# A fused local-attention and gated-MLP kernel: the order of up blocks and down products on TensorE

### What is the reference?

```python
w = exp(weight_gen - max(weight_gen, -1)); w = w / (sum(w, -1) + 1e-9)
y[b, s, h, :] = sum over k of w[b, s, h, k] * x_pad[b, s + k, h, :]
g = y @ w_gate
out = (g * sigmoid(g) * (y @ w_val)) @ w_out
```

### What was edited?

The table of runs is new: after the change the up blocks of slots 2 and 3, 4 and 5, 6 and 7, 9 and 10, and 11 and 0 (of the next group) follow each other directly, and the down products that stood between them come after the second one. In a run of two halves, `down` now goes through the token-tile positions outermost, so that both halves do position 0 before either does position 1. The number of instructions of each kind in a group, and their sizes, are unchanged.

```diff
-RUNS_IN_SLOT = [(((-4, 1), (-3, 0)), ((-3, 1), (-2, 0))), (((-2, 1), (-1, 0)), ((-1, 1),)), (), (((0, 0),),)] + [
-    (((k, 1), (k + 1, 0)),) for k in range(8)]
+RUNS_IN_SLOT = [
+    (((-4, 1), (-3, 0)), ((-3, 1), (-2, 0))),
+    (((-2, 1), (-1, 0)), ((-1, 1),)),
+    (),
+    (((0, 0),), ((0, 1),)),
+    (),
+    (((1, 0),), ((1, 1), (2, 0)), ((2, 1),)),
+    (),
+    (((3, 0),), ((3, 1), (4, 0)), ((4, 1),)),
+    (((5, 0),), ((5, 1), (6, 0))),
+    (),
+    (((6, 1), (7, 0)), ((7, 1), (8, 0))),
+    (),
+]
 LAST_RUNS = (((8, 1), (9, 0)), ((9, 1), (10, 0)), ((10, 1), (11, 0)), ((11, 1),))
...
             def down(run):
 
-                for n, j, half, first in run:
-                    down_waits(n, j, half, first)
-                    opens = (j, half) == (0, 0)
-                    for i in range(2):
+
+
+                for i in range(2):
+                    for n, j, half, first in run:
+                        if i == 0:
+                            down_waits(n, j, half, first)
+                        opens = (j, half) == (0, 0)
                         for low in (False, True) if opens else (True, False):
                             down_pass(n, j, half, i, low, enters=low != opens, leaves=low == opens)
```

### What does the profiler show before the change?

The page is one execution under the profiler, slowest core; times in us unless marked ns, Lnnn a source line. Parts: engine busy times, 40 slices in busy tenths (PEclk is TensorE's granted clock), DMA queues, the critical chain, the costliest instruction groups (busy, mean ns, idle before and its releaser), DMA issues.

```text
span 1296.5 us, 33469 instructions
## 1 busy us (share of the span) xinstructions
PE 1269.5 (98%) x13467; PEld 1116.4 (86%) x13467; DVE 976.6 (75%) x1403; ACT 643.5 (50%) x1133; POOL 7.1 (1%) x20
## 2 busy tenths in 40 slices
PE   5999999999999999999999999999999999999998
PEld 3888888889888888898888889888888988888887
DVE  7988777777787777777788777887778777777743
ACT  5544546444555446444455444555454454544552
POOL 2000000000000000000000000000000000000000
PEclk9999999999999999999999999999999999999999
DMA  9111001110001110111100011101011100110000
GB/s 273 73 44 44 13 32 44 44 44 29 30 32 44 44 45 14 34 43 44 45 22 35 32 45 44 44 14 43 33 44 44 45 14 32 44 44 13 14 14 13
DMA packets 13256, 53.46 MB, mean 41 GB/s; under 512 B 1327, under 2 KB 4527, under 8 KB 12974
## 3 DMA queue, kind: packets, MB, share of 16 engines
q1 hardware_dynamic: 13102, 51.25, 11.7%
HBM read 38.66 MB, written 12.58 MB: 40 GB/s over the span
## 4 chain that ended last, share of the span: by engine, by line
PE 93%; DVE 1%; issue 1%; ACT 0%; DVEq 0%
PE ps L407 58%; PE ps L461 32%; PE ps L408 2%; DVE hid L749 1%; PE ps L378 1%; ACT silu L590 0%; DVE stat L723 0%; DVE out_sb L708 0%; ACT out_half L580 0%; DVE hid_lo L701 0%; DVE attn_main L681 0%; DVE stat L727 0%; DVE attn_tail L682 0%; DVE stat L725 0%; DVEq L748 0%
## 5 line engine op out<-in xcount | busy, mean ns | idle before, releaser
L590 ACT ACTIVATE silu<-ps 128x512 f32<-128x512 f32 x384 | 230.0, 599 | 605.8 <-PE ps L407 605.7
L749 DVE TENSOR_TENSOR hid<-ps,silu 128x512 f32<-128x512 f32 x384 | 264.7, 689 | 293.3 <-PE ps L408 217.8
L461 PE MATMUL ps<-down_w,hid_hi 64*128 64x384 f32 x3072 | 469.3, 356 | 0.0
L461 PE MATMUL ps<-down_w,hid_lo 64*128 64x192 f32 x3072 | 396.6, 252 | 0.0
L461 PEld LDWEIGHTS ps<-down_w,hid_lo 64*128 64x128 f32 x3072 | 296.5, 187 | 15.3
L461 PEld LDWEIGHTS ps<-down_w,hid_hi 64*128 64x128 f32 x3072 | 292.8, 184 | 11.5
L701 DVE TENSOR_TENSOR hid_lo<-hid,hid_hi 128x512 fp32r<-128x512 f32 x384 | 261.9, 682 | 0.1
L573 ACT CAST hid_hi<-hid 128x512 fp32r<-128x512 f32 x384 | 235.2, 613 | 2.0 <-DVE hid L749 1.9
L670 DVE TENSOR_TENSOR prod<-slab,probs 128x768 f32<-128x768 f32 x192 | 182.9, 953 | 7.2 <-POOL slab L356 3.1
L407 PE MATMUL ps<-xt_hi,up_hi 64*128 64x512 f32 x384 | 155.3, 404 | 8.2 <-DVE hid L749 6.9
L408 PE MATMUL ps<-xt_hi,up_hi 64*128 64x512 f32 x384 | 155.3, 405 | 0.0
(11 more groups left out here) (86 smaller groups left out, 2658.4 us busy)
## 6 DMA issues: line engine op xcount, KB each, us to landing
slab<-in_x SPq DMA_DIRECT2D x30, 960.0 KB, 4.6
out<-out_sb SPq DMA_DIRECT2D x32, 384.0 KB, 2.4
probs<-in_weight_gen SPq DMA_DIRECT2D x1, 3136.0 KB, 18.8
up_raw<-in_moe_w_gate SPq DMA_DIRECT2D x4, 288.0 KB, 10.5
down_raw<-in_moe_w_out SPq DMA_DIRECT2D x1, 1152.0 KB, 9.4
slab<-in_x SPq DMA_DIRECT2D x1, 840.0 KB
up_raw<-in_moe_w_val SPq DMA_DIRECT2D x4, 192.0 KB, 11.0
slab<-in_x SPq DMA_DIRECT2D x1, 504.0 KB, 5.2
```

The lines of the kernel that those rows point to most:

```text
L461: last = nc.tensor.matmul(down_ps[:, t, 0:width], part[rows, t * P:(t + 1) * P], down_w[rows, j, 0:width], start=enters and (j, half) == ( ...
L590: nc.scalar.activation(silu[j % 2][:], gate_ps[bank(par, j)], ACT.Silu).then_inc(silu_done, 1)
L749: nc.vector.tensor_tensor(hid[j % RING][:], value_ps[bank(par, j)], silu[j % 2][:], ALU.mult).then_inc(hid_done, 1)
```

### What were the times without the change?

| what | value |
|---|---|
| median of three runs | 1299.39 us (1297.65 to 1299.45) |
| the profiled execution: its time, its span | 1298.32 us, 1296.5 us |
| VectorE, ScalarE busy | 976.6 us (75%), 643.5 us (50%) |
| granted TensorE clock, mean | 0.999 |
| chain that ended last | PE 93%, of it up blocks (L407, L408) 60%, down products (L461) 32% |
| one up block among down products, from 604.29 to 606.36 us | 2.07 us |
| two up blocks back to back, from 625.99 to 630.08 us | 4.09 us |
| four pairs of down passes, from 603.15 to 604.29 us | 1.14 us |
| eight pairs of down passes in slot 0, from 619.78 to 622.13 us | 2.35 us |

### What was predicted before the run?

TensorE, busy 98% of the span, was taken to bound the kernel. Waits, slot 9, coupled up blocks and input copies summed to about -0.1 us a group, -3 us over 32 groups: 1296.5 us, range 1286 to 1305 us.

### What happened to the run time?

New time over old: 1.0112, so slower.

| | before | after |
|---|---|---|
| median | 1299.29 us (6 runs, 1297.65 to 1300.69) | 1313.35 us (6 runs, 1311.51 to 1316.58) |
| the profiled execution: its time, its span | 1298.32, 1296.5 us | 1312.23, 1310.5 us |

The change makes the kernel slower: ratio 1.0112, with a 95% interval of 1.0102 to 1.0123. The time lies outside the range and on the side that had a chance of 0.24.

The account below looks back on a forecast made before the run.

Parts of the forecast that it names:

- the side that had a chance of 0.24: The outcome that the change makes the kernel slower; faster had 0.44, same 0.32.
- The wait: Half 1 right behind half 0 of its slot loses 0.07 us; two a group before, four after, net +0.15 us.
- the sum: All terms of a group added: about -0.1 us a group, over 32 groups -3 us.
- Turns are free: In `down`, taking token tiles in turns saves nothing by itself: the high-to-low step is 0.20 us either way.
- long and short bursts: Down bursts: length does not matter; eight pairs took 2.35 us, twice 1.14 plus 0.07.
- Slot 9: Its block's late first pass, waiting for slot 8's hidden tile, goes: -0.15 us a group.
- Blocks back to back: Four more couples of directly following up blocks save up to 0.2 us a group, on one reading's weak evidence.
- Slot 0's first pass: Next group's up block directly follows slot 11, about when ScalarE ends its input copies: +0.1 us a group.
- worst case of 1307 us: Strongest way to slower: late copies, late split for slot 10 and four new waits; each group loses 0.25 us net.
- the late copies: In the strongest way to slower, ScalarE's copies end later than reckoned; no separate size given.

Follow-up runs that it names:

- the turns alone: Kernel before with only the new loop in `down` (token-tile positions outermost), old table of runs: 1300.12 us, ratio 1.0015; with TensorE's loop also written out, 1292.36 us.

### Why was the prediction wrong?

**The main cause.** The change made the kernel 14 us slower above all because it put the second half of a slot's down products close behind the first. A slot's down products come in two halves of two pairs of passes each, and half 1 may write a PSUM bank only when half 0 has left it. With one pair of passes in between, half 1's weight load starts late: the step from the low to the high pass takes 0.16 in place of 0.09 us. That happens 2 times a group before and 7 times after: 4.0 us and 13.7 us in 27 of the 32 groups, 9.7 of the 13.7 us by which these groups became longer. With three halves moved to later bursts, so that only one such place a group was left, and the up blocks in twos as in the changed kernel, the time fell from 1313.35 to 1301.40 us. The Trainium skill, "Perfetto Trace Analysis", section "Tensor Engine Instruction (MATMUL, LD_WEIGHTS)", puts a matmul's semaphore update behind PSUM's acknowledgement of all its bytes; the trace agrees in that the load came 0.09 us after the shown end of the pass that it waited for. The second cause is the end of TensorE's loop, 5.1 us more in these groups, and the third a wait for an exponential, 3.0 us more; the gains are smaller than the three together.

**The wait was found, and counted wrong.** The prediction read this wait and its 0.07 us from the trace of before, and that its places were miscounted is the first step that failed: it counted two before and four after (slots 3, 5, 7, 8), net +0.15 us a group. It looked only for a half 1 that begins right behind half 0. A half 1 that stands alone at the end of a burst waits too, at its second position: its own first pair is the only one in between. That adds slots 5 and 7, and slot 1, whose wait the prediction had let go. Seven less two at 0.07 us is +0.36 us a group as measured, 0.21 more than forecast, which alone moves the forecast by 0.21 x 32 = 7 us, to some 1303 us, still inside the range. The other step that failed is the sum, which held only terms that recur in each group and put the loop's end and the exponential at nothing without a look at them. In the 27 groups the forecast of -0.1 us a group missed by 16.4 us: 5.6 us are the miscounted waits, 5.1 the loop's end, 3.0 the exponential, and 2.7 the sizes of the other terms.

**Turns are free: right.** The prediction said that two halves on one token tile save nothing by themselves, because a step from a high to a low pass takes 0.20 us with or without a change of tile. With the turns alone in the old table, all steps but the late ones sum to 1049.8 us in 27 groups, as they do before. That each pair takes some 0.28 us alike in long and short bursts held as well.

**Slot 9: right.** The late start of slot 9's block, put at 0.15 us a group, is gone: 5.3 us in 27 groups. It was 0.16 us in most groups and 0.33 in every fourth, which the one group that was read did not show.

**Blocks back to back: right in size.** Up to 0.2 us a group was expected from up blocks that follow each other directly; the passes within the up blocks, late first passes aside, became shorter by 3.5 us in 27 groups, 0.13 each.

**Slot 0's first pass: right.** +0.1 us a group was expected, for the next group's block, which was to meet ScalarE's input copies; +2.3 us in 27 groups is 0.09. That the copies are what it waits for was not tested.

**The exponential: overlooked.** In every fourth group ScalarE spends 1.28 + 0.95 + 1.28 us on an exponential and two table loads between two silus, and slot 5's block waits for the hidden tile behind it. The down products of slot 4 used to fill part of this; without them the wait rose from 0.5 to 1.0 us, 3.0 us in the six groups of the stretch. With three halves moved to later bursts, which made the burst ahead of slot 4 0.65 us shorter, the wait rose by 0.64 us in each of the six, from 6.1 to 9.9 us in all, so the coupling holds. The prediction took all groups to be alike and looked at one. The Trainium skill, "ScalarE: Activation LUTs", section "What ACT_TABLE_LOAD costs", gives about 1283 ns for the load, which the trace shows, and a drain of about 1380 ns besides, which it does not: the exponential starts 0.01 us behind its load, and the second load 0.02 us behind the exponential.

**The end of TensorE's loop: overlooked.** At four places in mid-run slot 0's block starts late, 2.3 us in all before and 7.4 after. With the loop written out these delays vanish, and the changed kernel takes 1298.10 us. But blocks in twos are not needed for this cost: the turns alone, with the old table, already raise it to 7.4 us, and down products put back between slots 11 and 0 leave it at 8.5. The traces of the six kernels with the loop show what its length goes with. At all 24 of these places slot 0's block starts 2.7 to 3.3 us behind a load of code, and the late start is what is left of that time behind TensorE's last pass. Before the change the load starts 1.9 to 2.2 us ahead of that pass, after the change 1.0 us, with the turns alone 0.5 to 1.5 us, with the down products put back 0.3 to 0.6 us. What starts the load was not found. With the loop written out the code queue carries 105 loads in place of 115, and a load 2.6 us ahead of slot 0's block at the first of these places delays nothing; nor is slot 0's block of group 31 late, ahead of which the loop does not jump back but ends. So the wait goes with the jump back.

How much slower the change is without the loop was not measured, since the kernel before was not run with its loop written out. An estimate from the traces: the 27 groups of the changed kernel take 1068.88 us then, and those of the kernel before 1064.87 less the 2.3 us at the loop's ends, so some 6 us of the 13.7 remain. The medians give the loop a larger share: writing it out took 15.3 us off the changed kernel, its trace only 10.8, and the difference stays open.

**The range.** The prediction's worst case of 1307 us had the late copies and four waits in it: three waits too few, and no event that is rarer than once a group. The measured 1313.35 us lies above even that.

### What carries over to other kernels?

When a schedule lets two pieces of work wait for each other, count each pass that waits, at each position, with the work that lies between it and its release: here two pairs in between cost nothing and one pair costs 0.07 us, once for each half, so the order within a burst mattered and its length did not. Before regrouping, look at one whole period of everything that does not recur in each group (here every fourth group and every sixth), because the work that is moved away may have been what covered it. And when an order of instructions is to be judged by less than a per cent on an engine that loops, time it with the loop written out as well: the turns that came out 0.15% slower were 0.5% faster in that form than the kernel before with its loop, part of which is the loop's own end. The clean comparison, both kernels with the loop written out, is the one that is missing here.

### What did the runs show of the hardware that was not expected?

The end of a loop pass on TensorE cost from 0.3 to 2.3 us over the usual step, with 0.3 to 0.8 and 1.5 to 2.3 us in two programs that have the same blocks, halves and instruction counts and differ only in the order of passes within a burst. The cost is the rest of 2.7 to 3.3 us from a load of code to the next group's first pass, in all 24 cases. The trace's "released by" named VectorE's hidden tile for 16 of these 24 late starts, and writing out the loop showed that it was not the cause.

A weight load that came 0.14 us late lengthened the passes by 0.07 us only.

Two up blocks without down products between them took 4.09 us before, 0.05 us less than two blocks of 2.07 us among down products; the reason was not looked for.
